# Attention, mish layer and routed experts: three shifts in the order of instructions

### Which function is being tuned?

```python
# attention: 16 heads (8 pairs), 768 tokens, width 64
q_bits = (q @ proj > 0); k_bits = (k @ proj > 0)       # 6 bits for each token
mask = bucket(q_bits)[:, None] == bucket(k_bits)[None, :]
attn = softmax(where(mask, q @ k.T / 8, -1e9)) @ v
# mish layer: 1536 tokens, 512 -> 2048 -> 512
y = mish(x @ w_in) @ w_out
# routed experts: 8 rounds of row and column normalisation of the gate
P = exp(y @ w_gate - max)
for _ in range(8):
    P /= P.sum(1) + 1e-9; P /= P.sum(0) + 1e-9; P *= N / E
out = sum(P[:, e] * (relu(y @ w1[e]) @ w2[e]) for e in range(8))
```

### What was edited?

In attention, the next pair's query bits and key bits stand behind steps 7 and 8 of a pair (counted from 0) where they stood behind 6 and 7, and the query mask behind step 8 where it stood behind 7; the numbering of the bank uses follows. The first `t1` copy of the experts stands between the second and third of the mish layer's last four moves on ScalarE, where it stood behind the fourth. In VectorE's order of the units that begin with a routing round (units 2 and 3), `make_u2` stands ahead of the round.

```diff
@@ attention
-        return 4 + 14 * pair + s + ((s > 6) + (s > 7) if pair + 1 < PAIRS else 0)
+        return 4 + 14 * pair + s + ((s > 7) + (s > 8) if pair + 1 < PAIRS else 0)
...
-        return side if pair == 0 else 4 + 14 * (pair - 1) + (7, 9)[side]
+        return side if pair == 0 else 4 + 14 * (pair - 1) + (8, 10)[side]
@@ attention, tensor
-            if s == 6 and pair + 1 < PAIRS:
+            if s == 7 and pair + 1 < PAIRS:
                 bits(pair + 1, 0)
-            if s == 7 and pair + 1 < PAIRS:
+            if s == 8 and pair + 1 < PAIRS:
                 bits(pair + 1, 1)
@@ mish layer, scalar
             for i in range(CT):
+                if c == NX - 1 and i == 2:
+                    meanwhile(M1)
                 act.activation(y_raw[:, i, c * NC:(c + 1) * NC], acc[i][:, :], ACT.Copy).then_inc(y_moved, 1)
@@ experts
+    def move_t1(act, q):
+        act.wait_ge(p1_done, q + 1)
+        if q >= 1:
+            act.wait_ge(u3_made, q)
+        act.activation(t1[:, :], bank_a, ACT.Copy).then_inc(t1_made, 1)
...
+        if k == 16:
+            move_t1(act, 0)
...
-            move_t1(q)
+            if u >= 1:
+                move_t1(act, q)
...
-            move_t1(r)
+            move_t1(act, r)
@@ experts, vector
+            make_u2(q)
             if u in EARLY_ROUND:
                 normalise_columns(EARLY_ROUND[u])
-            make_u2(q)
```

More of the change, by code:

```diff
@@ L1174, in w2_high @@
             act.activation(w2_hi[:, v % 4, :], stage_b[:, v % 2, :], ACT.Copy).then_inc(w2_hi_made, 1)
[L1176 to L1180, removed]
         def c11_high(q):
```

### What did one profiled run look like?

The page is one execution under the profiler, slowest core; times in us unless marked ns, Lnnn a source line. Parts: engine busy times, 40 slices in busy tenths (PEclk is TensorE's granted clock), DMA queues, the critical chain, the costliest instruction groups (busy, mean ns, idle before and its releaser), DMA issues.

```text
span 1512.9 us, 19793 instructions
## 1 busy us (share of the span) xinstructions
PE 1500.0 (99%) x7714; PEld 1294.7 (86%) x7714; DVE 705.3 (47%) x1248; ACT 556.4 (37%) x1034; POOL 561.1 (37%) x420
## 2 busy tenths in 40 slices
PE   7999999999999999999999999999999999999999
PEld 6777777888888888999889998899889998899888
DVE  7777774111122367645444544445444444444444
ACT  6777776444453432234222232232322312223221
POOL 5553554444443434325043151331522315324040
PEclk9999999999999999999999999999999999999999
DMA  5343333333331201011010110101101101011011
GB/s 170 105 137 115 105 93 105 104 97 98 98 97 42 72 0 57 0 57 56 1 56 2 55 57 0 57 15 42 56 1 56 38 19 57 1 56 49 8 37 61
DMA packets 38173, 88.32 MB, mean 58 GB/s; under 512 B 4736, under 2 KB 6912, under 8 KB 38080
## 3 DMA queue, kind: packets, MB, share of 16 engines
q1 hardware_dynamic: 37792, 86.92, 18.6%
q10 hardware_dynamic: 288, 0.13, 0.0%
HBM read 74.26 MB, written 3.15 MB: 51 GB/s over the span
## 4 chain that ended last, share of the span: by engine, by line
PE 97%; DMA 1%; DVE 1%; POOL 0%; ACT 0%; SPq 0%; issue 0%; POOLq 0%
PE ps L1061 12%; PE ps L1062 12%; PE ps L1060 11%; PE wide_ps L992 10%; PE wide_ps L994 10%; PE wide_ps L993 10%; PE ps L363 5%; PE ps L348 4%; PE ps L703 3%; PE wide_ps L650 3%; PE wide_ps L649 3%; PE ps L702 3%; PE wide_ps L648 3%; PE ps L701 3%; PE wide_ps L304 2%; PE wide_ps L305 2%
## 5 line engine op out<-in xcount | busy, mean ns | idle before, releaser
L1062 PE MATMUL ps<-w_lo,ge_hi 128*128 128x512 f32 x768 | 300.2, 391 | 0.0
L1061 PE MATMUL ps<-w_hi,ge_lo 128*128 128x512 f32 x768 | 299.9, 391 | 0.0
L1060 PE MATMUL ps<-w_hi,ge_hi 128*128 128x512 f32 x768 | 299.4, 390 | 0.0
L939 POOL TENSOR_TENSOR w_lo<-stage_a,w_hi 128x512 fp32r<-128x512 f32 x64 | 63.6, 1014 | 513.9 <-ACT w_hi L1149 513.9
L1332 DVE SCALAR_TENSOR_TENSOR out_sb<-ps,route,out_sb 128x512 f32<-128x512 f32 x168 | 126.2, 751 | 228.4 <-PE ps L1062 228.4
L1189 ACT ACTIVATE ge_hi<-c 128x384 fp32r<-128x384 f32 x192 | 96.9, 525 | 296.5 <-DVE c L1294 167.0
L1062 PEld LDWEIGHTS ps<-w_lo,ge_hi 128*128 128x128 f32 x768 | 144.1, 188 | 30.3
L1061 PEld LDWEIGHTS ps<-w_hi,ge_lo 128*128 128x128 f32 x768 | 144.1, 188 | 28.7
L1060 PEld LDWEIGHTS ps<-w_hi,ge_hi 128*128 128x128 f32 x768 | 144.2, 188 | 28.4
L992 PE MATMUL wide_ps<-xa_hi,w_hi 128*128 128x384 f32 x448 | 150.6, 336 | 1.0 <-DVE u L1277 0.6
L994 PE MATMUL wide_ps<-xa_hi,w_lo 128*128 128x384 f32 x448 | 150.1, 335 | 0.0
(11 more groups left out here) (172 smaller groups left out, 2966.8 us busy)
## 6 DMA issues: line engine op xcount, KB each, us to landing
staged<-slices SPq DMA_DIRECT2D x44, 512.0 KB, 3.7
stage_a<-slices SPq DMA_DIRECT2D x32, 512.0 KB, 5.2
stage_b<-slices SPq DMA_DIRECT2D x64, 256.0 KB, 3.0
k_raw<-k_t SPq DMA_DIRECT2D x16, 384.0 KB, 4.7
q_raw<-q_t SPq DMA_DIRECT2D x14, 384.0 KB, 3.5
v_sb<-v_p SPq DMA_DIRECT2D x16, 192.0 KB, 2.5
out<-out_sb SPq DMA_DIRECT2D x12, 256.0 KB, 2.0
q_mask<-q_st SPq DMA_DIRECT2D x14, 192.0 KB, 3.7
```

The costliest lines, as they stand in the source:

```text
L1060: pe.matmul(bank, ge_hi[:, f, rows], w2_hi[:, f, :], start=(f == 0), stop=False)
L1061: pe.matmul(bank, ge_lo[:, f, rows], w2_hi[:, f, :], start=False, stop=False)
L1062: last = pe.matmul(bank, ge_hi[:, f, rows], w2_lo[:, f, :], start=False, stop=(f == 3))
```

### How fast was the old version?

| | |
|---|---|
| median of three runs | 1516.96 us (1513.46 to 1517.3) |
| the profiled execution | 1514.72 us, span 1512.9 us |
| TensorE busy | 1500.0 us, 99% of the span |
| VectorE, ScalarE, GpSimd busy | 705.3, 556.4, 561.1 us |
| share of TensorE in the chain that ended last | 97% |
| mean granted clock of TensorE | 0.999 |

### Did it help?

Change in run time: -0.44%.

The changed kernel takes 1509.57 us (median of 6 runs, 1508.54 to 1510.62), the kernel before 1516.62 us in the same comparison (6 runs, 1513.46 to 1517.56). The ratio is 0.9956, 95% interval 0.9943 to 0.9968; of 1516.62 us that is 6.7 us, between 4.9 and 8.6. The profiled execution took 1509.53 us.

What follows compares the result with a forecast made beforehand. TensorE was taken to bound the kernel nearly everywhere, so only stalls could be won: 4.1 - 0.4 + 1.2 + 0.5 + 0.5 = 5.9 us. With the earlier median near its runs' upper end, 1510.4 us was expected, range 1507.0 to 1514.0.

Steps and rivals of the forecast that it cites:

- The main cause: First bits of pair 1: moving them behind step 7 removes most idle time and the slow value products, 4.1 us.
- the slow stretch: Value products right behind the wait for `t_q`: 2.83 us where they normally take 1.51; forecast gain 1.3 us.
- a new wait: Key bits of pair 1: `t_k`, wanted 3 us earlier, could take up to 1 us; 0.4 taken off the sum.
- The idle time left: TensorE ahead of pair 1's first bits: some 0.6 to 0.8 us still idle after the move.
- The later pairs: Turning of step 9, late behind ScalarE's query mask: 0.25 us in each of 6 pairs, 1.2 us likely, 1.5 at best.
- a like gap at the step after: Later pairs, the step after step 9: a similar gap closing too, counted within 0.25 us per pair.
- its worst case: Query-bit comparison, key mask's copy, ScalarE's mask each 0.5 us late in 7 pairs, `t_k` wait as long as the old: 1518 us.
- The early `t1` copy: Experts: the copy ends before the sixth product, removing a 0.43 us wait and the pipeline's restart, about 0.5 us.
- Making `u2`: Experts, ahead of the routing round: removes 0.57 us and its restart, about 0.6; delayed `c11_low` and `u3` may give some back.

### Why was the prediction right, and where a term of it was not?

The forecast was 1510.4 us, within 1507.0 to 1514.0; measured were 1509.57 us. It had a sum of 5.9 us for the gain; the measured ratio makes it 6.7 us (4.9 to 8.6), the two traces 5.3. The main cause, one long wait of TensorE and a slow stretch behind it, was named rightly, and one smaller term was nearly nothing.

**The main cause: the long wait ahead of the first bits of the next pair, and the halved clock behind it.** In the kernel before, TensorE stood idle for 3.47 us while a transfer filled `t_q`, which the bits (the sign products) of the next pair's queries read, and its granted clock then fell to 0.50 for over 3 us, 1.2 instead of 2.4 GHz. With the bits one step later, 2.96 us of work fit into the wait, 1.28 us of idle time are left and the clock stays at 1.00. With this part of the change alone the kernel took 1510.81 us against 1514.87, 4.06 us less; with all of the change but this part 1513.38, 1.49 us less. The forecast took the slow stretch from a slow group of value products (2.83 us instead of 1.51) and did not say what made it slow. That it was the clock shows with 34 idle transposes put into the wait: the clock stayed at 1.00, the group took 1.51 us, and the kernel 1513.63 us, 1.24 less than before with more work.

**The size of that term.** The forecast was 4.1 us, less 0.4 for a new wait. By the traces it is 3.7 us from the turning of step 6 to that of step 9: 2.96 us of work moved into the wait and 1.60 of clock, less 0.77 us because the first bits started that much later after the turning of step 6 (29.56 - 24.44 against 29.10 - 24.75), less 0.17 for a new gap ahead of the key bits, which makes 3.6. That the total meets the forecast is partly luck, as its parts were off in both directions. The idle time left was 1.28 us where 0.6 to 0.8 were forecast: the copy into `t_q` took 5.3 us from its issue to its landing in the trace after, 4.7 before. The clock's share was put at 1.3 us from the value products alone; with the idle time filled by transposes, the matmuls from the first bits to the turning of step 9 took 8.77 us instead of 10.37, so it is 1.60 us, as scores and turnings beside them were slow too. And the wait for `t_k`, the copy that the key bits read, for which the forecast took off 0.4 us and up to 1, did not appear: TensorE's list of waits after has none. The Trainium skill ("TensorE: Matmul & The Clock Gate", Terms) puts the penalty at the throttled time times the missing share of the clock. In the trace before the granted clock was 0.81, 0.50, 0.50, 0.50 and 0.98 in the five windows of 1 us from 30 to 35 us; by that rule the missing shares, 0.19 + 0.50 + 0.50 + 0.50 + 0.02, make an estimate of 1.71 us, and the 1.60 us of the traces are near it. The same page (Part 1) says that the rate which this clock gate lets through is either half or full; the rows agree, being at 0.50 and 1.00 in every window but those in which it changed.

**The later pairs: the step that failed.** The forecast took 1.2 us from them, since the turning (the transposes) of step 9 came 0.18 us late in each with ScalarE's query mask ahead of it. Six times 0.18 us is only 1.1; the rest was for a like gap at the step after, which the trace before doesn't have. The first gap did close, from 1.62 to 1.44 us behind the value products, but another opened: the key bits, now only a step's scores and turning behind the query bits, start 0.74 us behind the turning instead of 0.57. They wait for the bank that VectorE's comparison of the query bits (1.02 us, ending 0.15 us ahead of them in pair 1) has to read first. A pair got 0.02 to 0.05 us shorter, 0.17 us in all. The forecast had this comparison only in its worst case. That the comparison ends the wait is read from the timeline; no run took it away.

**The experts.** The early `t1` copy, which ScalarE makes and the second product waits for, gave 0.70 us in the trace (0.5 forecast): 0.59 at the wait itself and 0.11 as the first two matmuls behind a wait start 0.28 us apart and not 0.17. Making `u2`, for which product `p7` waits, ahead of VectorE's routing round took away 0.84 us in the same way (0.6 forecast), of which 0.41 came back, nearly all at once: the round ends late, and `c11_low` behind it, which reads the bank that the next `p1` writes, delays that product to 0.49 us behind its predecessor instead of 0.17. That leaves 0.4 us where 0.5 were forecast. One operation of the round lasted 1.29 us where the same one takes 0.26 at another time; that this made the round late is read from the trace, as no run took it away.

**The rest.** The measured difference of medians, 7.05 us, is about 1.7 us over that of the traces. The profiled run of before took 1514.72 us, where the median in that comparison was 1516.62; in 23 later runs of that kernel, of which the profiled one is one, the median was 1514.87, which stands 5.3 us above 1509.57. The forecast had started from a median of 1516.96 and taken off 0.7 us for that beside its sum; from 1514.87 its sum of 5.9 would have given 1509.0. So the gain by medians of six runs came out larger than the change is by the traces. The spread of those 23 goes with the clock: the five of those 23 runs with a mean granted clock of 1.000 took 1513.31 to 1513.79 us, the seven with 0.996 or 0.997 took 1516.06 to 1516.97. None of the runs of the changed kernel was below 0.999; its three at 1.000 took 1508.54 to 1509.53 us. A mean that rounds to 1.000 leaves at most 0.0005 of 1513 us, an estimate of 0.8 us, for missing clock, and the fall in the trace before is 1.71; so in those five runs the whole fall can't have come, and the changed kernel's three at 1.000 are at least 3.8 us ahead of them even so: most of the gain is the idle time and the smaller moves, not the clock. Whether the runs at 0.996 and 0.997 have to do with this one wait stays open: in the kernel with the wait put back, none of 10 runs was below 0.998, and with the wait filled by transposes none of 11 was below 0.999.

### What carries over to other kernels?

A kernel whose TensorE is busy for 99% of the span can still be bettered where it stands idle once for several microseconds: the price is the idle time and also the slow stretch behind it, which the list of waits doesn't show. Put work that is ready ahead of the wait. Where a gap comes from two engines taking turns on two banks, moving the work by a step may only move the gap: follow each consumer of the bank in the new order before a gain is booked for it.

### What did the runs show of the hardware that was not expected?

The granted clock fell only after TensorE was at work again: idle from 25.6 to 29.1 us, 1.00 until past 30, 0.50 from 31 to 34 although TensorE was busy all that time. With the first pair's bits put back into the changed kernel it was the same: idle for 4.11 us until 29.32, 1.00 until 30, 0.71 in the window behind it and 0.50 from 31 to 33. The idle time of 2.04 us, with only the first pair's bits moved, and that of 1.28 us, with the whole change, were followed by no fall.

Some small VectorE operations of the routing round stretched while a GpSimd operation ran, and ended with it. In the changed kernel, the `route` product started at 576.62, 0.11 us behind a GpSimd subtraction of 1.29 us, and took 1.29 us instead of 0.26. The kernel before has the same in another operation of the round:

```profile
578.75 1.29 POOL L944 TENSOR_TENSOR w_lo<-stage_b,w_hi 128x512 fp32r<-128x512 f32 x1 [2.74 <-ACT w_hi L1174]
578.99 1.17 DVE L1355 SCALAR_TENSOR_TENSOR route<-route,col_r 128x96 f32<-128x96 f32 x1
```

It ended at 580.16 us, 0.12 us behind GpSimd's 580.04. The Trainium skill ("GPSIMD Engine Reference", Specifications) says that GpSimd shares its SBUF interface with VectorE, with contention for VectorE operations that have two SBUF inputs or run in a mode with two ports; the two above have two such inputs, and the trace agrees. The `col_e` step after, with one small input, was stretched as well: it took 1.54 us from 569.62 (usually 0.17), ending 0.03 us behind a GpSimd operation. Not all were: the sums over rows, which read one SBUF input, took their usual 0.25 us at 564.62, beside a GpSimd operation that ran from 564.43 to 565.18. `u2`, which reads one of its inputs from PSUM, took its usual 0.56 us beside a GpSimd operation (574.38, GpSimd from 573.87).
